# Where GpSimd splits the first expert's weights in an attention and mixture-of-experts kernel

**Trace summary.** One profiled execution on the slowest core, in us unless ns is written; L12 is line 12 of the kernel. 1 busy time (PEld: TensorE's weight loads), 2 busy tenths in 40 slices (PEclk: granted clock), 3 DMA queues, 4 the chain that ended last, 5 costly groups with the idle time before them and its releaser, 6 DMA issues.

```text
span 1022.8 us, 17645 instructions
## 1 busy us (share of the span) xinstructions
PE 926.6 (91%) x5042; PEld 785.2 (77%) x5043; DVE 480.6 (47%) x910; ACT 395.1 (39%) x884; POOL 529.9 (52%) x658
## 2 busy tenths in 40 slices
PE   4899999999998179999999999999189999999997
PEld 3888888888887058888888888887168887887886
DVE  3798988998998732222222222221443323332222
ACT  1687887887887212222222222221012222222221
POOL 5466666666667576888965564767691100000000
PEclk9999999999999679999999999999589999999999
DMA  7423223223231515877742424335331001001001
GB/s 154 78 40 65 46 46 65 46 43 68 46 145 44 182 53 195 288 248 267 252 179 90 166 94 154 128 118 186 93 123 42 24 18 62 21 1 42 1 1 41
DMA packets 101901, 101.12 MB, mean 99 GB/s; under 512 B 69664, under 2 KB 69664, under 8 KB 101344
## 3 DMA queue, kind: packets, MB, share of 16 engines
q1 hardware_dynamic: 90112, 72.74, 23.8%
q0 software_dynamic: 4400, 14.42, 4.5%
q10 hardware_dynamic: 7344, 13.37, 3.6%
HBM read 78.24 MB, written 22.28 MB: 98 GB/s over the span
## 4 chain that ended last, share of the span: by engine, by line
PE 61%; DVE 6%; issue 2%; DMA 1%; ACT 1%; POOL 0%; DVEq 0%; ACTq 0%; POOLq 0%
PE h_ps L1185 5%; PE h_ps L1187 5%; PE y_ps L1232 5%; PE y_ps L1234 5%; PE h_ps L1186 5%; PE y_ps L1233 5%; PE d_ps L1285 4%; PE d_ps L1287 4%; PE d_ps L1286 4%; PE g_ps L1261 4%; PE g_ps L1262 4%; PE g_ps L1263 4%; PE ht_ps L1217 2%; PE xgt_ps L1175 1%; DVE one_max L802 1%
## 5 line engine op out<-in xcount | busy, mean ns | idle before, releaser
L532 POOL TENSOR_TENSOR w<-w_raw,w 128x1024 fp32r<-128x1024 f32 x80 | 191.3, 2392 | 6.7
L976 DVE TENSOR_TENSOR ht_lo<-ht_ps,ht_hi 128x512 fp32r<-128x512 f32 x56 | 36.1, 687 | 243.4 <-ACT ht_hi L737 243.4
L431 POOL TENSOR_SCALAR w<-w_raw 128x1024 fp32r<-128x1024 f32 x80 | 85.9, 1074 | 85.8 <-PE y_ps L1234 70.9
L648 ACT ACTIVATE probs<-sc_ps,stats 128x768 f32<-128x768 f32 x96 | 95.5, 995 | 18.0 <-DVE stats L804 16.5
L828 DVE TENSOR_TENSOR pt_lo<-pt_ps,pt_hi 128x384 fp32r<-128x384 f32 x192 | 97.9, 549 | 3.3 <-ACT pt_hi L657 3.0
L802 DVE TENSOR_REDUCE one_max<-sc_ps 128x1 f32<-128x768 f32 x96 | 91.9, 957 | 14.9 <-PE sc_ps L1077 12.6
L1077 PE MATMUL sc_ps<-k,q 128*128 128x384 f32 x384 | 87.5, 351 | 10.6 <-POOL k L431 7.7
L746 ACT ACTIVATE y_sb<-y_ps 128x512 f32<-128x512 f32 x28 | 16.8, 599 | 198.8 <-PE y_ps L1234 198.8
L657 ACT ACTIVATE pt_hi<-pt_ps 128x384 fp32r<-128x384 f32 x192 | 84.7, 492 | 16.2 <-PE pt_ps L1088 15.5
L1185 PE MATMUL h_ps<-w,xt_hi 128*128 x224 | 90.8, 405 | 0.1
L1232 PE MATMUL y_ps<-w,ht_hi 128*128 x224 | 87.9, 393 | 2.3 <-DVE ht_lo L976 2.3
(11 more groups left out here) (165 smaller groups left out, 2105.1 us busy)
## 6 DMA issues: line engine op xcount, KB each, us to landing
w_raw<-in_moe_w SPq DMA_DIRECT2D x32, 1024.0 KB, 5.1
y_slots<-y_sb ACTq DMA_DIRECT2D x28, 256.0 KB, 2.0
x_slots<-x_sb SPq DMA_DIRECT2D x26, 256.0 KB, 2.3
q_in<-in_q SPq DMA_DIRECT2D x32, 192.0 KB, 3.1
k_in<-in_k SPq DMA_DIRECT2D x32, 192.0 KB, 3.8
xg<-x_slots ACTq DMA_DIRECT2D x23, 256.0 KB, 3.4
w_raw<-in_moe_w_in SPq DMA_DIRECT2D x4, 1024.0 KB, 4.9
w_raw<-in_moe_w_out SPq DMA_DIRECT2D x4, 1024.0 KB, 5.0
```

The costliest lines, as they stand in the source:

```text
L532: G.tensor_tensor(lo, src, hi.bitcast(F32), ALU.subtract).then_inc(w_sem, 1)
```

**Starting point.**

| What | Value |
|---|---|
| median of three runs | 1021.13 us (1019.46 to 1022.82) |
| the profiled execution's own time | 1024.59 us |
| its span in the profile | 1022.8 us |
| TensorE busy | 926.6 us, 91% of the span |
| VectorE busy | 480.6 us, 47% |
| GpSimd busy | 529.9 us, 52% |
| high half of a weight half piece, GpSimd (`w<-w_raw`, L431) | 80 times, mean 1074 ns |
| low half of a weight half piece, GpSimd (L532) | 80 times, mean 2392 ns |
| granted TensorE clock, mean | 0.964 |

**Reference program.**

```python
# attention: B, H, S, D = 2, 8, 768, 64
q_bucket, k_bucket = ...            # 6 sign bits of q @ proj and k @ proj
scores = scale * np.matmul(q, k.transpose(0, 1, 3, 2))
scores = np.where(q_bucket == k_bucket, scores, -1e9)
x = softmax(scores) @ v             # 16 heads, rearranged to 1536 x 512
# experts: E, F = 8, 1024
noisy_logits = x @ w_gate + np.log1p(np.exp(x @ w_noise)) * noise
top2, top2_w = ...                  # the two largest and their softmax
for e in range(E):                  # for each of the two choices
    h = np.maximum(x[mask] @ w1[e], 0.0)
    out[mask] += top2_w * (h @ w2[e])
# dense: d_ff = 2048
h = out @ w_in
return (h - np.tanh(h)) @ w_out
```

**Modification.** The pass before last is taken out of the loop on every engine, so that it can differ from the passes before it. In the last two passes GpSimd now splits one half piece of the first expert's weights after the work of steps 2, 5, 8 and 11: pieces 0 and 1 in the pass before last, pieces 2 and 3 in the last. The four half pieces between attention and the first slot list are gone from there. The loads of pieces 0 and 1 are issued ahead of the loads of the last two heads, those of pieces 2 and 3 after them.

```diff
         def over_heads(eng, body):
             body(0, True, False)
-            with eng.Fori(1, ITERS - 1) as it:
+            with eng.Fori(1, ITERS - 2) as it:
                 body(it, False, False)
+            body(ITERS - 2, False, False)
             body(ITERS - 1, False, True)
...
-            with sp.Fori(1, ITERS) as it:
+            with sp.Fori(1, ITERS - 1) as it:
                 load_head(it, 0)
                 load_head(it, 1)
...
             sp.wait_ge(x_sem, PAIRS // 2)
             store_rows(0, NT)
-            for n in range(4):
-                load_piece(n)
+            load_piece(0)
+            load_piece(1)
+            load_head(ITERS - 1, 0)
+            load_head(ITERS - 1, 1)
+            load_piece(2)
+            load_piece(3)
...
-                    if last and r % 2 and r >= 5:
-                        split_piece(0, (r - 5) // 4, (r - 5) // 2 % 2)
+                    if isinstance(it, int) and it >= ITERS - 2 and r % 3 == 2:
+                        n = 4 * (it - (ITERS - 2)) + r // 3
+                        split_piece(0, n // 2, n % 2)
...
             place_o(PAIRS - 2, HEADS - 1, 2)
             place_o(PAIRS - 1, HEADS - 1, 4)
-
-            for c in range(2, 4):
-                for half in range(2):
-                    split_piece(0, c, half)
```

**Estimate beforehand.** A dependent VectorE chain bounds the stretch from attention to the first slot lists, TensorE the rest to the end; -7.3 us gained plus 5 lost, about -2.5, gives 1018.5 us, range 1013.5 to 1023.5.

**Outcome.** Run time stayed within half a per cent, up by 0.40%.

The changed kernel takes 1025.34 us (median of 20 runs, 1021.94 to 1028.95) beside 1020.99 us for the kernel before (20 runs). The ratio is 1.0040, 95% interval 1.0028 to 1.0051: slower by 4.35 us, outside the range that was forecast. The profiled execution took 1026.01 us, with a span of 1024.3 us.

A forecast was written before the change was run, and what follows sets the result against it.

The forecast's parts named there:

- The gain behind attention: Between attention and first slot lists: emptying GpSimd pulls the VectorE chain, first gathers and first expert forward by about 7.3 us.
- That the gain reaches the end: After the first expert starts: TensorE is the limit to the end, so the 7.3 us gain should reach it.
- The price in attention: Last two passes: 1 to 1.5 us lost per moved half piece, 4 to 6 us; up to 1 us in the last.
- Both mechanisms: Pass before last: GpSimd, full at 41.6 of 41 us, feeds TensorE's q and k parts; its splits also hold VectorE.
- Holding VectorE: Pass before last: a split holds VectorE too; a row-statistics operation within one took 2.23 us, and softmax waits for it.
- GpSimd's lateness: Pass before last: four splits add 13.8 us, filling GpSimd, which feeds q and k parts with about one step of slack.
- The slack: Pass before last: GpSimd feeds the next heads' q and k parts to TensorE with about one step of slack.
- the likeliest case: Whole kernel: about 2.5 us faster, 1018.5 us; faster by over 0.3% was given chance 0.45.
- The prediction's own way to end slower: Pass before last: saturated GpSimd's q and k splits hold up TensorE, plus VectorE stalls, some 10 us: 1024 us; slower, chance 0.19.

The follow-up runs named there:

- the last kernel: Against the kernel with all eight half pieces as fills: four fills kept in the last pass, the other four put behind attention; 1013.79 us, ratio to the kernel before 0.9940.

**Why the prediction was wrong.**

The measured outcome, 4.35 us slower, is the difference of two large terms: the stretch between the last logits and the first gather became 7.8 us shorter (24.89 to 17.11 us), and the last part of attention, from step 8 of the sixth pass on, became 12.0 us longer (87.1 to 99.1 us). The main cause is that four half pieces of weight splitting were put into the pass before last. There they held small VectorE operations on which softmax waits, and stood in GpSimd's queue ahead of q parts that TensorE needed at once: TensorE's waits behind VectorE rose from 4.8 to 7.0 us, those for q parts from 0 to 4.8. With the splits put back where they were and all else of the change kept, the kernel took 1020.93 us, ratio 0.9995 to the kernel before.

- **The gain behind attention: right.** The forecast was 7.3 us, from four groups of small VectorE operations of 8.67 us that should fall to 1.4. They fell to 1.33, and the stage gained 7.8 us. The reason given was right too: with those four splits replaced by fills (`memset`) that keep GpSimd as busy but read no SBUF, the same operations took 0.26 us each, and the kernel gained 5.9 us.
- **That the gain reaches the end: right.** From the first gather on both kernels take the same time (660.6 and 660.3 us).
- **The price in attention: the step that failed.** The prediction had "1 to 1.5 us lost per moved half piece, so 4 to 6 us" and "up to 1 us" for the last pass, 5 in the sum (its own terms allow 4 to 7, and -7.3 + 5 is -2.3, which it rounded to -2.5); it measured 12.0 us. Both mechanisms that it named were there, but it priced them as one estimate per half piece, not added up from rows, where each has its own cost. Holding VectorE: two kinds of small operations rose from 13.8 to 22.0 us in all, and with all eight half pieces as fills, with which they took 10.7 us, this part of attention took 7.3 us less than in the changed kernel and the whole kernel 1017.60 us. GpSimd's lateness: TensorE waited 4.8 us for q parts behind the weights, before not at all; taking the four fills out of the pass before last brought this part of attention down by another 7.0 us (91.75 to 84.77) and the wait to nothing, though part of this is held operations too (10.7 to 9.2 us). The two together are 2.3 us more than 12.0: the last kernel holds its small operations less than the kernel before did (9.2 and 13.8 us), and the kernel before took 87.1 us here in the execution that was profiled, where two other runs with the same splits in attention took 85.6.
- **The third cost was left out.** After the longer pauses TensorE was granted half its clock in some stretches of about 4 us; over the two passes the mean fell from 0.98 to 0.93, and the same matmuls (560 and 561) took 80.9 us of busy time instead of 78.0. In two runs with attention as in the kernel before the clock was 1.00 and they took 76.3 and 76.4 us.
- **The slack: the sign that was misread.** Before, GpSimd was busy 27.82 of 41.00 us, and the sum with the new work, 41.6, was worked out rightly. But the likeliest case still counted on q and k parts about one step ahead, and a share of busy time was not what decided: from step 8 of the sixth pass to step 8 of the seventh the changed kernel's GpSimd was busy 34.94 of 45.56 us, not full, and yet late for what stood right behind a half piece. The third half piece stood ahead of a v part due in the same step, and the q part behind both came 3.16 us late; behind the first half piece alone a q part was 1.60 us late. The prediction's own way to end slower, that GpSimd lags and its q and k splits hold up TensorE, with VectorE's stalls, some 10 us and 1024 us in all, is what happened in kind and nearly in size; only the waits for k parts did not rise (1.9 to 0.6 us).

What stays open: how the 12 us divide exactly, since single executions differ here by 1.5 us. The runs show that neither the holds nor the lateness alone makes them, and cutting each half piece into quarters, which took most holds away and made GpSimd busier, left the time at 1025.65 us. The clock's part was not run by itself, and neither was the part of the last pass's four splits at their new steps.

**What to carry to other kernels.**

Work moved out of an empty stretch has to be priced where it lands, from that stretch's rows: price the lateness of everything right behind the work in the receiving engine's queue, even if that engine does not come out full, apart from what the work does to a neighbour. Small VectorE operations that stretch to the end of a GpSimd instruction are held, not slow; look for them on a serial chain, where the holds add up (7.3 of the 7.8 us gained here). Before an engine's busy share is read as room, look at which of its outputs another engine needs in every step.

**What the runs showed of the hardware.**

Which VectorE operations a GpSimd instruction holds depends on both. Beside the 2.34 us subtraction, operations with two SBUF inputs were held to its end (1.90 and 2.40 us for 0.26), and so was a `TENSOR_SCALAR` on 2 columns (1.98 us). Those that read PSUM were not (`pt_lo<-pt_ps,pt_hi` took 0.54 to 0.56 us all 54 times in the last part of attention), nor were twelve maximum searches that read SBUF (0.92 us together, with GpSimd splitting and with GpSimd idle). Beside a fill, which reads nothing, operations with two SBUF inputs ran free, and a `TENSOR_SCALAR` on 24 columns was still held for 0.97 us. GpSimd's work did not stretch in turn: in the last two passes and behind attention the subtraction of 1024 columns took 2.34 to 2.40 us.
